# Fused attention and two expert layers: the ninth transpose of a query tile moves to a bank of its own

**Profiler page.** One profiled execution on the slowest core, in us unless ns is written; L12 is line 12 of the kernel. 1 busy time (PEld: TensorE's weight loads), 2 busy tenths in 40 slices (PEclk: granted clock), 3 DMA queues, 4 the chain that ended last, 5 costly groups with the idle time before them and its releaser, 6 DMA issues.

```text
span 1243.3 us, 23770 instructions
## 1 busy us (share of the span) xinstructions
PE 1207.5 (97%) x7172; PEld 1058.4 (85%) x7173; DVE 864.0 (69%) x1850; ACT 685.2 (55%) x1351; POOL 430.9 (35%) x329
## 2 busy tenths in 40 slices
PE   6999999999999999989999999999999999999998
PEld 5888888888888888868989898989889778888886
DVE  7888888888888888876475666656597665252254
ACT  7888888888888888864332222222244434242144
POOL 4533344444444433033222222222234244242244
PEclk9999999999999999999999999999999999999999
DMA  7444333334444443415310101010042353232140
GB/s 211 109 124 116 94 106 99 110 110 113 122 113 122 122 122 85 138 36 173 127 52 1 51 0 51 0 51 0 1 162 93 120 179 125 91 122 92 50 164 31
DMA packets 70225, 117.73 MB, mean 95 GB/s; under 512 B 6912, under 2 KB 36752, under 8 KB 70178
## 3 DMA queue, kind: packets, MB, share of 16 engines
q1 hardware_dynamic: 66034, 106.63, 28.5%
q0 software_dynamic: 4112, 10.50, 2.5%
q10 hardware_dynamic: 32, 0.02, 0.0%
HBM read 79.19 MB, written 15.84 MB: 76 GB/s over the span
## 4 chain that ended last, share of the span: by engine, by line
PE 50%; DVE 2%; DMA 1%; POOL 1%; issue 1%; ACT 0%; DVEq 0%; SPq 0%; POOLq 0%
PE y_ps L1785 16%; PE hid L1770 15%; PE y_ps L1850 9%; PE hid L1844 8%; PE y_ps L1836 1%; PE hid L1816 1%; DVE we_parts L1050 1%; DMA rs_dram<-inv_rows 0%; POOL g_l L1284 0%; DMA x_rows<-y_dram,in_ids 0%; DMA inv_bc<-rs_dram 0%; PE log_ps L1829 0%; POOL x_out L317 0%; DVE wo L134 0%; DVE o_sb L1626 0%
## 5 line engine op out<-in xcount | busy, mean ns | idle before, releaser
L627 DVE TENSOR_TENSOR pT_l<-tp,pT_h 128x512 fp32r<-128x512 f32 (+1 forms) x432 | 229.5, 552 | 60.8 <-ACT pT_h L478 56.6
L478 ACT ACTIVATE pT_h<-tp 128x512 fp32r<-128x512 f32 (+1 forms) x432 | 206.6, 494 | 79.1 <-PE tp L780 73.6
L780 PE MATMUL tp<-ident,prob 128*128 128x128 f32 x1296 | 211.7, 280 | 8.1 <-DVE pT_l L627 5.2
L1284 POOL TENSOR_TENSOR g_l<-g_f,g_h 128x384 fp32r<-128x384 f32 x96 | 103.4, 1077 | 305.0 <-ACT g_h L1342 304.9
L1373 ACT ACTIVATE ex<-hid 128x384 f32<-128x384 f32 x96 | 47.2, 492 | 266.8 <-PE hid L1770 266.8
L1770 PE MATMUL hid<-x_h,wi 128*128 128x384 f32 x672 | 186.9, 339 | 0.0
L1785 PE MATMUL y_ps<-wo,g_h 128*128 128x512 f32 x576 | 180.5, 395 | 4.6 <-POOL g_l L1284 3.9
L767 PE MATMUL out_ps<-pT_h,v_hl 128*128 128x256 f32 (+1 forms) x576 | 174.3, 317 | 3.6 <-DVE x_raw L643 2.2
L633 DVE TENSOR_REDUCE own_max<-sc 128x1 f32<-128x1024 f32 x144 | 174.9, 1215 | 1.7 <-PE sc L730 0.5
L519 ACT ACTIVATE prob<-sc,neg_max 128x1152 f32<-128x1152 f32 x144 | 176.0, 1222 | 0.0
L780 PEld LDWEIGHTS tp<-ident,prob 128*128 128x128 f32 x1296 | 141.9, 141 | 27.2 <-issue 20.9
(11 more groups left out here) (269 smaller groups left out, 2153.4 us busy)
## 6 DMA issues: line engine op xcount, KB each, us to landing
we_raw<-in_moe_w_dram SPq DMA_DIRECT2D x48, 512.0 KB, 4.2
qTs<-qT SPq DMA_DIRECT2D x30, 320.0 KB, 5.6
stage_q<-in_q_dram SPq DMA_DIRECT2D x16, 576.0 KB, 6.1
v_raw<-in_v_dram SPq DMA_DIRECT2D x16, 576.0 KB, 7.7
k_mix<-kT SPq DMA_DIRECT2D x32, 288.0 KB, 3.4
stage_k<-in_k_dram SPq DMA_DIRECT2D x15, 576.0 KB, 4.6
y_dram<-y_sb SPq DMA_DIRECT2D x7, 768.0 KB, 3.6
inv_bc<-rs_dram SPq DMA_DIRECT2D x32, 144.0 KB, 2.9
```

Source lines behind the costliest of these rows:

```text
L478: nc.scalar.activation(pT_h[:, j:j + n, at:at + P], bank(odd, r)[:, 0:n * P].rearrange("p (j n) -> p j n", n=P), ACT.Copy).then_inc(high_d ...
L627: nc.vector.tensor_tensor(pT_l[:, j:j + n, at:at + P], bank(odd, r)[:, 0:n * P].rearrange("p (j n) -> p j n", n=P), pT_h[:, j:j + n, at:at ...
L780: last = nc.tensor.transpose(bank(buf, r)[:, n * P:(n + 1) * P], prob[buf][:, j * P:(j + 1) * P], ident[:, :])
L1284: nc.gpsimd.tensor_tensor(g_l[:, b, :], g_f[:, b, :], g_h[:, b, :], ALU.subtract).then_inc(g_split, 1)
```

**Timings so far.**

- Median of 3 runs: 1245.02 us (1242.98 to 1246.92)
- Profiled execution, its span: 1245.03 us, 1243.3 us
- Busy in the span: PE, PEld, DVE, ACT, POOL: 97%, 85%, 69%, 55%, 35%
- Granted TensorE clock: 9 tenths or more in every slice
- Attention ends, first feed-forward matmul: 556.6 us, 557.07 us
- Tiles (exponentials) in 100 to 500 us, in all: 108, 144
- Transposes of probabilities, all 1296: 211.7 us busy, 280 ns each
- Reciprocal of the sums, 9x128, 16 times: 945 ns each

**Computes.**

```python
q_pool = q.reshape(B, H, S // 2, 2, D).mean(axis=3)      # B, H, S, D = 4, 8, 1152, 64
scores = D ** -0.5 * np.matmul(q_pool, k.transpose(0, 1, 3, 2))
scores = scores - np.max(scores, axis=-1, keepdims=True)
attn = np.exp(scores)
attn = attn / (np.sum(attn, axis=-1, keepdims=True) + 1e-09)
x = np.matmul(attn, v)                                    # to (2304, 512)
h = x @ w_in                                              # 512 x 2048
y = np.where(h > 0, h, np.exp(np.minimum(h, 0)) - 1) @ w_out
expert = argmax(cosine(y, expert_emb) / tau)              # one of 8, with its softmax as gate
out = gate * (np.maximum(y @ w1[expert], 0) @ w2[expert])
```

**Patch.** The rounds of a tile's transposes go in the order 2, 0, 1, all ahead of the last part of the scores. Round 2, the ninth block, goes into the free columns of the middle score bank instead of a `tp` bank, and the last part of the scores waits until that block has been copied and its rest taken. VectorE takes that rest and the sum of the finished product ahead of the tile's maximum. The sums are inverted in SBUF as 128x9 and transposed later, into the same score bank. At the borders, part of the weights' early rounding, the last scaling and the choice of the most used experts are placed elsewhere.

```diff
+    ORDER = (2, 0, 1)
+    PLACE = {r: n for n, r in enumerate(ORDER)}
+    INVERT_AT, TURN_AT = 0, 2
+        turned_inv, ninth = sc[0:TILES, S:S + P], sc[:, S + P:S + 2 * P]
...
         def bank(odd, r):
-            return tp[(odd + r) % 2]
+            return ninth if r == 2 else tp[(odd + r) % 2]
...
@@ scalar: pair @@
                     if before:
-                        high(*tile, 0, first_pair)
-                        high(*tile, 1, first_pair)
+                        for r in ORDER:
+                            high(*tile, r, first_pair)
                     act.wait_ge(max_ready, T + 1)
...
-                    if before:
-                        high(*tile, 2, first_pair)
                     if s in AV_LAST and not (start and s < 3):
                         g, back = AV_LAST[s]
                         copy_low(4 * (i - back) + g, g)
@@ vector @@
-            def invert(i, av):
-                sums = out_ps[0:TILES, INV_AT:INV_AT + P]
-                dve.wait_ge(av_done, av)
-                nc.vector.tensor_scalar(sums, sums, 1e-9, None, ALU.add).then_inc(den_ready, 1)
...
-                nc.vector.reciprocal(inv_rows[:, :], sums).then_inc(inv_copied, 1)
+            def invert(i, par):
+                dve.wait_ge(exp_done, 9 * i + 9)
+                nc.vector.tensor_scalar(row_den[:, :], row_sum[par][:, :], 1e-9, None, ALU.add).then_inc(den_ready, 1)
+                dve.wait_ge(den_ready, i + 1)
+                nc.vector.reciprocal(row_inv[:, :], row_den[:, :]).then_inc(inv_ready, 1)
+            def copy_inv(i):
+                dve.wait_ge(inv_turned, i + 1)
...
+                nc.vector.tensor_copy(inv_rows[:, :], turned_inv).then_inc(inv_copied, 1)
...
+                    if not (start and s == 0):
+                        rest(T - 1, (s - 1) % TILES, (par + s + 1) % 2, 2)
+                    if s == INVERT_AT and not start:
+                        invert(i - 1, 1 - par)
+                    (add_low of the finished product, moved here from behind the maximum)
                     dve.wait_ge(scores_ready, T + 1)
...
+                    if s == TURN_AT and not start:
+                        copy_inv(i - 1)
...
                     if not (last and par and s == TILES - 1):
                         max_own(T + 1, (s + 1) % TILES, (par + s + 1) % 2)
-                    if not (start and s == 0):
-                        rest(T - 1, (s - 1) % TILES, (par + s + 1) % 2, 2)
@@ tensor @@
+            def turn_inv(i):
+                pe.wait_ge(inv_ready, i + 1)
+                nc.tensor.transpose(turned_inv, row_inv[:, :], ident[:, :]).then_inc(inv_turned, 1)
             def transpose_p(T, r, buf):
-                if not (isinstance(T, int) and T < 1 and r < 2):
-                    pe.wait_ge(rest_done, 3 * T + r - 1)
+                if r == 0 and not (isinstance(T, int) and T < 1):
+                    pe.wait_ge(rest_done, 3 * T)
...
                     if before:
-                        scores(par, s, 2, buf).then_inc(scores_ready, 1)
+                        transpose_p(T - 1, 2, 1 - buf)
                         transpose_p(T - 1, 0, 1 - buf)
                         pe.wait_ge(kq_copied, kq_count(i, s, par, last))
                         transpose_p(T - 1, 1, 1 - buf)
+                        pe.wait_ge(rest_done, 3 * (T - 1) + 1)
+                        scores(par, s, 2, buf).then_inc(scores_ready, 1)
...
-                        pe.wait_ge(rest_done, 3 * (T - 1) + 1)
+                        pe.wait_ge(rest_done, 3 * (T - 1) + 2)
...
-                        transpose_kq(i + di, (par + di) % 2, u, bank((par + s + 1) % 2, 2)[:, P:P + RC])
-                    if before:
-                        transpose_p(T - 1, 2, 1 - buf)
+                        transpose_kq(i + di, (par + di) % 2, u, tp[(par + s + 1) % 2][:, 0:RC])
...
@@ feed_forward_and_experts @@
-    EARLY = ((0, 1), (1, 0), (1, 1))
+    EARLY, EARLY_LAST = ((0, 1), (1, 0)), (1, 1)
-    PICK_AT, FETCH_AT, ROOT_AT, GATE_AT = 0, 1, 3, 4
+    PICK_AT, FETCH_AT, ROOT_AT, GATE_AT = 0, 3, 4, 5
-                    if first and fc == 2:
+                    if first and fc == 0:
                         finish_gpsimd(pool)
...
```

More of the change, by code:

```diff
@@ L182, in attention @@
     EARLY_KEYS = 1
-    INV_AT = 512 - P
+    INVERT_AT, TURN_AT = 0, 2
     def prep_round(s):
@@ L239, in attention @@
         zero_row = x_out[0:1, 0:DM]
+        row_den = sb("row_den", [P, TILES], F32)
+        row_inv = sb("row_inv", [P, TILES], F32)
         norm = sb("emb_norm", [E, 7], F32)
@@ L264, in attention @@
         av_done, o_copied, o_added = sem("av_done"), sem("o_copied"), keep_sem("o_added")
-        den_ready, inv_copied = sem("den_ready"), keep_sem("inv_copied")
+        den_ready, inv_ready, inv_turned, inv_copied = sem("den_ready"), sem("inv_ready"), sem("inv_turned"), keep_sem("inv_copied")
         inv_stored, inv_loaded, x_scaled, x_stored = (keep_sem(n) for n in ("inv_stored", "inv_loaded", "x_scaled", "x_stored"))
@@ L296, in first_bank, with spread_inv @@
             return {0: tp[0], 1: tp[0], 2: tp[1], 5: out_ps, 8: tp[0]}[u][:, 0:RC]
-        def scale_out(sp, i):
+        def spread_inv(sp, i):
             sp.wait_ge(inv_copied, i + 1)
@@ L306, in scale_out, with store_scaled @@
                 sp.dma_start(inv_bc[D * h:D * h + D, :], rs_dram[bass.ds(i, 1), h * SQ:(h + 1) * SQ].broadcast_to([D, SQ])).then_inc(inv_loaded, 16)
+        def store_scaled(sp, i):
             sp.wait_ge(x_scaled, i + 1)
@@ L379, in pair @@
                 if not (first and par == 0):
-                    scale_out(sp, i - 1)
+                    spread_inv(sp, i - 1)
+                    store_scaled(sp, i - 1)
             sp.dma_start(q_raw[0][:, :, :], q_v[0]).then_inc(first_q_loaded[0], 16)
@@ L396, in _ @@
             sp.wait_ge(zero_stored, 16)
+            spread_inv(sp, PAIRS - 1)
         def split_kq(eng, ops, i, par):
@@ L472, in high @@
             def high(T, i, s, odd, r, first_pair):
-                if r == 0 and not (first_pair and SLOT_FREE[s] <= 0):
+                if r == ORDER[0] and not (first_pair and SLOT_FREE[s] <= 0):
                     act.wait_ge(av_done, 4 * i + SLOT_FREE[s])
-                act.wait_ge(p_transposed, 3 * T + r + 1)
+                act.wait_ge(p_transposed, 3 * T + PLACE[r] + 1)
                 j, n, at = ROUND * r, P_ROUND[r], SLOT[s] * P
@@ L522, in pair @@
                         di, u = prep_round(s)
-                        if before:
-                            act.wait_ge(p_transposed, 3 * T)
-                        copy_kq(i + di, u, bank((par + s + 1) % 2, 2)[:, P:P + RC], (par + di) % 2)
-                    if before:
-                        high(*tile, 2, first_pair)
+                        copy_kq(i + di, u, tp[(par + s + 1) % 2][:, 0:RC], (par + di) % 2)
                     if s in AV_LAST and not (start and s < 3):
@@ L566, in _ @@
             two_pairs(act, pair)
-            for r in range(3):
+            for r in ORDER:
                 high(9 * PAIRS - 1, PAIRS - 1, TILES - 1, 1, r, False)
@@ L624, in rest @@
             def rest(T, s, odd, r):
-                dve.wait_ge(high_done, 3 * T + r + 1)
+                dve.wait_ge(high_done, 3 * T + PLACE[r] + 1)
                 j, n, at = ROUND * r, P_ROUND[r], SLOT[s] * P
@@ L643, in add_low @@
                 nc.vector.tensor_tensor(x_raw[par][D * head:D * head + D, col:col + n], out_ps[0:D, 0:n], o_low[:, 0:n], ALU.add).then_inc(o_added, 1)
-            def invert(i, av):
-                sums = out_ps[0:TILES, INV_AT:INV_AT + P]
-                dve.wait_ge(av_done, av)
-                nc.vector.tensor_scalar(sums, sums, 1e-9, None, ALU.add).then_inc(den_ready, 1)
+            def invert(i, par):
[5 more added lines that the diff above has]
+                dve.wait_ge(inv_turned, i + 1)
                 if not (isinstance(i, int) and i < 1):
                     dve.wait_ge(inv_stored, 16 * i)
-                dve.wait_ge(den_ready, i + 1)
-                nc.vector.reciprocal(inv_rows[:, :], sums).then_inc(inv_copied, 1)
+                nc.vector.tensor_copy(inv_rows[:, :], turned_inv).then_inc(inv_copied, 1)
             def pair(i, par, first, last):
@@ L658, in pair @@
                     T = 9 * i + s
+                    if not (start and s == 0):
+                        rest(T - 1, (s - 1) % TILES, (par + s + 1) % 2, 2)
+                    if s == INVERT_AT and not start:
+                        invert(i - 1, 1 - par)
+                    last_s = (s - 1) % TILES
+                    if last_s in AV_LAST and not (start and s < 4):
+                        g, back = AV_LAST[last_s]
+                        back += s == 0
+                        if g == 0 and not first:
+                            dve.wait_ge(x_scaled, i - 1)
+                        add_low(4 * (i - back) + g, g, (par + back) % 2)
                     dve.wait_ge(scores_ready, T + 1)
@@ L670, in pair @@
                         copy_emb()
```

(62 more changed lines are left out.)

**Effect.** The kernel now needs 1.2% more time.

The changed kernel takes 1260.26 us, the median of 4 runs (1260.17 to 1260.95), against 1245.15 us before: a ratio of 1.0123, with a 95% interval of 1.0106 to 1.0141. It is slower, and the time lies above the range that was given.

The account below looks back on a forecast made before the run. TensorE was taken to bound the attention: about 29 us of waits removed, 21 us added, net about 8; with about 1 us at the border and some smaller waits, 11 us in all: 1234 us, between 1214 and 1253.

Parts of the forecast that it names:

- the sum: Over the attention's tiles: about 29 us of old waits removed, 21 us of new wait added, net about 8 us gained.
- two old waits: On TensorE: second four transposes await the previous ninth's bank; a product awaits the sums' inversion; about 29 us over 143 tiles.
- one new wait: Last scores wait for the ninth's bank: 0.1 us in 79 tiles, 0.2 us in 64, together 21 us.
- cover: TensorE's nine transposes, about 0.97 us, during which the ninth's copy and rest were to proceed.
- The chain from the ninth to the last scores: Ninth transpose 0.29 us, copy and rest 0.29 each, three handovers about 0.18: 1.05 us until its bank is back.
- The borders: At the border into the feed-forward part, the reciprocal leaves the chain's end: about 1 us more gained.
- The strongest way to the other side: ScalarE and VectorE's closed round misses the cover by 0.3 us every tile: 43 us against 29, near 1258; slower 0.22.

**Why the prediction was wrong.**

**The main cause.** Giving the ninth transpose the score bank tied the last scores (the 128-column part of a tile's scores) to that block and put them behind the row of transposes. Putting the ninth and the tile's order back, with the rest of the change kept, took the kernel from 1260.3 to 1231.1 us: this one part costs 29 us, and the rest of the change gains 14. A tile is 3.884 us in the changed kernel and 3.661 us with the order put back. Most of the 0.22 us between them, by the starts in the traces:

| | us a tile | us in 143 tiles |
|---|---|---|
| the wait for the ninth's rest in place of the old bank's: marked 0.152 instead of 0.155; not marked, 0.054 at the end of every row and 0.028 at the last scores (0.294 instead of 0.266), whose first weights are loaded only then | 0.079 | 11 |
| ninth in the row 0.109 instead of 0.054 beside the keys | 0.055 | 8 |
| key and query transposes and products 1.365 to 1.424, which wait for the rests that VectorE now takes later | 0.059 | 8 |
| last scores behind the transposes, the wait apart: their step 0.205 to 0.266, the end of the row 0.927 to 0.911, main scores 1.063 to 1.037 | 0.019 | 3 |

That the last scores wait in every tile shows in their weight load, which begins 0.05 us behind the end of the ninth's rest in all 117 tiles. The wait's size there is taken from the old kernel with nine transposes in a row, the last scores behind them and no such wait: its rows that nothing holds (12 tiles) take 0.911 us, against 0.965. The cut of the 29 us into these four is read from the traces, and it was not run apart. Run alone in the old kernel, the moves cost other sums, as they shift other waits too: the ninth in the row made the attention 2.4 us longer, and the last scores behind the row made the kernel 73 us longer. That the third line is VectorE's lateness is inferred from the waits (TensorE's key and query transposes waited 3.6 us in 100 to 500 us for a rest, and not at all with the order put back), not from a run.

**The step that failed** was the sum. It took off two old waits, 29 us, and added one new wait, 21 us. First, it had a silent term: the move was priced by waits alone, as if TensorE's other work took as long in any order and no rest came later for it. The last three lines above put this at 19 us. The row of nine (put at 0.97 us) was used only as cover for the ninth's bank; what the ninth had cost at its old place, 0.05 us, was not asked, though the trace of the kernel before had it (390.69 to 390.75 us). Second, the new wait was mis-sized: it is 0.152 + 0.054 + 0.028 = 0.234 us a tile, 33 us and not 21. It was expected as 0.1 us in most tiles and 0.2 us behind the copy of a finished product's low half; it is 0.08 us in most and about 0.43 us behind that copy, which holds ScalarE. The chain from the ninth to the last scores was put at 1.05 us over a cover of 0.97; they are 0.96 and 0.91.

**What was right.** The old waits were sized well, at 29 us: the row's 0.156 us a tile is 22 us, and the new inversion shortened the loop by 8.7 us with the old order kept. With the borders' 5 us that makes 36 us off, and the new wait and the silent term 52 us on: 16 us more, where 15 were measured. That the ninth's bank comes back late where ScalarE copies the low half first was right too. Moving that copy behind the ninth's took the row's marked waits from 0.152 to 0.018 us a tile, 19 us, and 15 us off the time, to 1245.0 us, so most of that wait counts on the way to the end.

**The borders** were put at 1 us. The first expert product moved 5.4 us less than the last exponential (15.8 against 21.2 us), so they are worth about 5.

**The strongest way to the other side** came near the time, 1258 us, in good part by luck. It had the engines' closed round (exponential, ninth, rest, last scores, maximum) miss the cover by 0.3 us in every tile, 43 us. The cover is missed in every tile, but by 0.08 us in most and 0.43 in four of nine, 33 us; the other 19 us came from work and rests that it did not name.

**On the weight loads.** Behind the products with the values (256 or 320 columns) the two last scores start 0.06 us apart. Behind transposes they start 0.14 us apart, with the first one's weights loaded 0.03 us ahead, when they need not wait, and 0.16 us apart in the changed kernel, where that load begins with its product. The Trainium skill, on the page "TensorE: Matmul & The Clock Gate", section "Back-to-back issue gap", says that the spacing in a sustained stream is set by the load and the product together, and gives about 81 ns at 128 columns. The traces here agree that the load counts, but show no one figure: at 128 columns it is 0.06 us, 0.109 us (transposes in a row) or 0.14 us, by what stands in front.

**On the shared bank.** That the last scores wait for the rest of a block that lies in other columns of their bank is the program's choice. The Trainium skill, on the page "PSUM — Partial Sum Buffer", section "PSUM bank collisions raise a hardware error", asks for such a guard by bank and quadrant, in the simple version by bank, and not by address. No run here tried it without.

**What to carry to other kernels.**

When a bound engine's instructions are reordered to end a wait, price the new order as well as the wait: read in the trace from start to start what each small piece costs behind its present neighbour, and what the same kind of piece costs behind the new one. Here the ninth transpose cost 0.05 us between others and a long product and 0.11 us in a row, and two short products 0.06 us behind long ones and 0.14 us behind transposes. Take the size of a wait from a start that follows its release by the same time in every tile, and not from the marked idle time alone: here a wait of 0.08 us a tile, 12 us in all by the starts, was not marked. And when a result comes later in the tile, look at who takes it: VectorE, which takes its work in order, reached the late scores first and stood still for about 1 us a tile, with all that it had to do next, until other work was placed in front.

**What the runs showed that was not expected.**

Moving two 128-column products behind eight transposes cost 73 us (1318.0 against 1245.0 us), though their own step grew by only 0.07 us a tile, 10 us. By the waits, the rest comes from VectorE, which stood for about 1 us 95 times in 400 us, about once a tile, and was then late with what TensorE needed. The changed kernel, which places the ninth's rest and the product's sum in that gap, has 24.6 us of this wait in place of 95.5. No run moved VectorE's work alone, so what that placing is worth by itself is not shown; with it, the late scores still lose to the old order by 29 us.
